# Attention into a two-layer perceptron: the intermediate laid out by features, then tokens

**Profile.** How to read it: one execution, slowest core, us unless ns; L and a number is a source line. 1 busy time by engine, 2 the same in 40 slices (tenths; PEclk the granted TensorE clock), 3 DMA queues, 4 the chain that set the end, 5 groups by cost and what they waited for, 6 DMA issues and landing times.

```text
span 1282.5 us, 26523 instructions
## 1 busy us (share of the span) xinstructions
PE 1248.8 (97%) x10104; PEld 1112.0 (87%) x10104; DVE 819.8 (64%) x1653; ACT 645.1 (50%) x1201; POOL 506.6 (39%) x576
## 2 busy tenths in 40 slices
PE   7899999999999989999999999998999999999998
PEld 6777777777777769999999999998999999999997
DVE  3778888788888868867677777774343434343433
ACT  3777777777777746534344443445432323232322
POOL 4677777777777447311111111126711111111110
PEclk7899999999999999999999999998999999999999
DMA  3324223322221123000000000003300000000000
GB/s 93 83 67 109 57 58 77 107 76 57 58 70 45 53 58 102 31 1 0 0 0 0 0 0 1 1 26 99 115 26 1 25 0 25 0 25 0 9 17 25
DMA packets 85919, 51.12 MB, mean 40 GB/s; under 512 B 40512, under 2 KB 75328, under 8 KB 85824
## 3 DMA queue, kind: packets, MB, share of 16 engines
q1 hardware_dynamic: 85824, 49.82, 14.4%
HBM read 45.09 MB, written 4.72 MB: 39 GB/s over the span
## 4 chain that ended last, share of the span: by engine, by line
PE 56%; DVE 3%; POOL 2%; ACT 1%; issue 1%; DMA 0%; SPq 0%; ACTq 0%; POOLq 0%; DVEq 0%
PE y_ps L1035 28%; PE h_ps L1012 28%; DVE act_out L1199 1%; POOL arg L989 1%; POOL w_in_late_lo L974 1%; DVE act_out L1192 1%; DVE act_out L1206 0%; POOL w_out_late_lo L974 0%; DVE act_out L1214 0%; ACT act_out L1102 0%; DMA stage<-in_moe_w_in_dram 0%; DVE arg L1181 0%; ACT g_hi L1119 0%; ACT x_hi L1156 0%; ACT w_in_late_hi L1146 0%
## 5 line engine op out<-in xcount | busy, mean ns | idle before, releaser
L1119 ACT ACTIVATE g_hi<-act_out 128x384 fp32r<-128x384 f32 x192 | 100.7, 525 | 253.7 <-DVE act_out L1214 214.2
L362 POOL TENSOR_SCALAR probs<-probs,exp_inv 128x1152 f32<-128x1152 f32 x144 | 175.2, 1229 | 111.9 <-DVE exp_inv L733 111.1
L1186 DVE TENSOR_SCALAR arg<-h_ps 128x384 f32<-128x384 f32 x96 | 53.5, 557 | 233.5 <-PE h_ps L1012 233.4
L743 DVE TENSOR_SCALAR_CACHE_REDUCE probs<-score_ps 128x1152 f32<-128x1152 f32 x128 | 168.7, 1355 | 48.7 <-PE score_ps L419 48.7
L673 ACT ACTIVATE probs<-probs,neg_max 128x1152 f32<-128x1152 f32 x144 | 181.1, 1257 | 27.1 <-DVE probs L743 22.4
L1012 PE MATMUL h_ps<-x_hi,w_in_late_lo 128*128 128x384 f32 x576 | 193.6, 336 | 0.0
L1012 PE MATMUL h_ps<-x_hi,w_in_late_hi 128*128 128x384 f32 x576 | 193.6, 336 | 0.0
L1012 PE MATMUL h_ps<-x_lo,w_in_late_hi 128*128 128x384 f32 x576 | 193.3, 336 | 0.0
L989 POOL TENSOR_SCALAR arg<-arg 128x384 f32<-128x384 f32 x96 | 63.1, 657 | 293.9 <-DVE arg L1181 293.9
L989 POOL TENSOR_SCALAR act_out<-act_out 128x384 f32<-128x384 f32 x96 | 51.5, 537 | 316.4 <-ACT act_out L1111 316.4
L437 PEld LDWEIGHTS ring_ps<-ident,probs 64*128 64x128 f32 x2592 | 129.4, 140 | 40.9 <-issue 25.5
(11 more groups left out here) (100 smaller groups left out, 2908.7 us busy)
## 6 DMA issues: line engine op xcount, KB each, us to landing
k_raw<-in_k_dram SPq DMA_DIRECT2D x32, 288.0 KB, 4.3
v_raw<-in_v_dram SPq DMA_DIRECT2D x32, 288.0 KB, 3.1
q_raw<-in_q_dram SPq DMA_DIRECT2D x32, 256.0 KB, 3.7
stage<-in_moe_w_in_dram SPq DMA_DIRECT2D x32, 256.0 KB, 3.1
stage<-in_moe_w_out_dram SPq DMA_DIRECT2D x32, 256.0 KB, 2.7
out_dram<-stage SPq DMA_DIRECT2D x12, 192.0 KB, 2.1
out_dram<-stage SPq DMA_DIRECT2D x12, 128.0 KB, 2.3
q_raw<-in_q_dram SPq DMA_DIRECT2D x32, 32.0 KB, 3.7
```

The source lines that it names most:

```text
L362: nc.gpsimd.tensor_scalar(probs[:, r, hd, :], probs[:, r, hd, :], exp_inv[:, r, hd:hd + 1], 1.0, ALU.mult, ALU.mult).then_inc(probs_made, 1)
L743: nc.vector.tensor_scalar(probs[:, r, hd, :], score_ps[:, at:at + S], -SCORE_SCALE, None, ALU.mult, ALU.min, accum_out=neg_max[:, r, hd:hd ...
```

**Starting point.**

| | before |
|---|---|
| time, median of 3 | 1283.71 us |
| profiled execution: its own time | 1284.29 us |
| its span in the profile | 1282.5 us |
| mean granted TensorE clock | 0.985 |
| TensorE matmuls busy | 1248.8 us (97%) |
| VectorE busy | 819.8 us (64%) |
| ScalarE busy | 645.1 us (50%) |
| GpSimd busy | 506.6 us (39%) |
| issue of one store on the sync engine, median | 0.35 us |
| a store from issue to landing, median | 2.1 us |
| TensorE's longest waits in the perceptron | 3.8 us (for ScalarE's copy of x), 3.6 us (for the low part of g) |
| DMA moved | 51.12 MB, mean 40 GB/s |

**Reference program.**

```
q_pool = q.reshape(B, H, S // 2, 2, D).mean(axis=3)
scores = q_pool @ k^T / sqrt(D)
attn = exp(scores - max) / (sum + 1e-9)
x = (attn @ v).transpose(0, 2, 1, 3).reshape(B * S // 2, H * D)
h = x @ w_in;  g = h * cos(h);                               x = g @ w_out
h = x @ w_in2; g = where(h > 0, h, exp(min(h, 0)) - 1);      out = g @ w_out2
```

**Change tried.**

`x_t` becomes `[P, DC, TOK]`, features outermost and then all 2304 tokens, instead of `[P, B, DC, SQ]`. A block is 384 tokens in a row. Where a pair's sums go, the index is worked out from batch and chunk. Each of the three result tiles of a block is then 128 rows in a row of the output, stored by one transfer of 256 KB; before, each block went out in six transfers of 192, 64, 128, 128, 64 and 192 KB. The rest of the kernel is as it was.

```diff
-        x_t = top.enter_context(nc.sbuf_tensor("x_t", [P, B, DC, SQ], f32))
-        x_flat = x_t[:, :, :, :].rearrange("p b c s -> p (b c s)")
+        x_t = top.enter_context(nc.sbuf_tensor("x_t", [P, DC, TOK], f32))
...
-                    to = x_flat[:, p * SQ + half * NV:p * SQ + (half + 1) * NV]
+                    b, c = divmod(p, DC)
+                    to = x_t[:, c, b * SQ + half * NV:b * SQ + (half + 1) * NV]
...
-                    for m, row, b, s, rows in PIECES:
+                    for m in range(OT):
...
-                        sp.dma_start(out_view[b, bass.ds(t * TPB + s, rows), :], stage[row:row + rows, m, :])\
+                        sp.dma_start(out[bass.ds(t * TB + m * P, P), :], stage[:, m, :])\
                             .then_inc(out_stored, 16)
...
-                    sp.wait_ge(out_stored, t * (16 * len(PIECES)) + 16 * len(PIECES))
+                    sp.wait_ge(out_stored, t * (16 * OT) + 16 * OT)
...
-                x = x_t[:, :, :, bass.ds(t * TPB, TPB)].rearrange("p b c s -> p c b s")
-                return (x, *(xs[:, :, :].rearrange("p c (b s) -> p c b s", b=B) for xs in x_split))
+                return (x_t[:, :, bass.ds(t * TB, TB)], *(xs[:, :, :] for xs in x_split))
...
-                        copy(x_t[:, :, m, bass.ds(t * TPB, TPB)],
-                             y_ps[:, m, 0:TB].rearrange("p (b s) -> p b s", b=B)).then_inc(taken, 1)
+                        copy(x_t[:, m, bass.ds(t * TB, TB)], y_ps[:, m, 0:TB]).then_inc(taken, 1)
```

More of the change, by code:

```diff
@@ L44, in attention_moe_kernel @@
     TB = 384
-    TH = TB // 2
     NBLK = TOK // TB
-    BPB = SQ // TH
     HR = 4
@@ L870, in attention_moe_kernel @@
             DVE_TILES = [OUT_TILES[layer] - ACT_TILES[layer] for layer in range(LAYERS)]
[L872 to L880, removed]
             SECOND = {j: [(0, j - FLAG)] for j in range(FLAG, FT)}
```

**Outcome.** Change in run time: -0.16%.

| | before | after |
|---|---|---|
| time, median | 1283.71 us (19 runs, 1282.31 to 1285.26) | 1281.75 us (19 runs, 1279.88 to 1283.28) |
| ratio, with its 95% interval | | 0.9984 (0.9977 to 0.9991) |
| profiled execution: its own time | 1284.29 us | 1282.24 us |
| its span | 1282.5 us | 1280.5 us |
| end of the last matmul to end of the span | 5.4 us | 3.4 us |

The kernel became faster by 0.16%, about 2.0 us (0.09 to 0.23% by the interval). The last matmul ends at 1277.08 us before and at 1277.06 us after, so the difference between the two profiles lies behind it.

What follows compares the result with a forecast made beforehand. The prediction took TensorE's matmuls to bound the perceptron, leaving only the end: up to 1.9 us from earlier issue, cut by landing 786 KB at 270 GB/s to about 1.0 us less, so 1282.7 us, range 1281.0 to 1284.2.

Steps and rivals of the forecast that it cites:

- TensorE sets the pace, and the layout changes no durations: Perceptron, 940 to 1277 us: TensorE busy for all 337 us; splits (0.51, 0.55 us) and copies (0.45 us) keep their durations.
- The last store can be issued near 1277.9 rather than 1279.8, up to 1.9 us less: Kernel's end: with three stores the last issue comes when VectorE's last copy ends, up to 1.9 us less.
- At 270 GB/s, 786 KB need 2.9 us from near 1277.9, so only 1.0 us is left: Kernel's end: bytes through at 1280.8, end near 1281.5 rather than 1282.5, about 1.0 us less.
- It then carries 256 KB rather than 64 KB: Kernel's end: the last store grows from 64 KB to 256 KB, right behind two others of that size.
- The sum of the forecast: Whole kernel: about 1.0 us less, giving 1282.7 us, which is 0.08%.
- The larger store or a shifted phase at the layer boundary could cost 1 to 2 us: Last store or layer boundary: costs exceed the issues saved, adding 1 to 2 us, near 1285.5 us; slower by over 0.2%: 0.06.
- The chances: Whole kernel: faster by over 0.2% 0.08, within 0.2% 0.86, slower by over 0.2% 0.06.

**Why the prediction was right in its direction and too small in its gain.**

The main cause of the measured gain is that stores are issued one behind the other on the sync engine, and both kernels end about 2.6 us after the last of them is issued. Six stores put the last issue 2.7 us behind the last matmul, three put it 0.9 us behind. The rest of the 2.0 us is that from the last issue to the end it took 2.7 us before and 2.55 us after. With the layout of before and three stores the tail, from the last matmul to the end, was 3.35 us; with the new layout and six stores it was 5.3 us.

- **"TensorE sets the pace, and the layout changes no durations."** Right. From the first high part of x to the last matmul's end it took 816.7 us before (460.38 to 1277.08) and 816.9 us after (460.20 to 1277.06). The copies of attention's sums took 454 ns in both, the high part 509 ns in both, and the low part 550 and 552 ns. With the new layout and six stores as before, the kernel measured 0.9997 of before (0.9988 to 1.0007), with a tail of 5.3 us against 5.4. So the layout alone gave nothing that these runs resolve.
- **"The last store can be issued near 1277.9 rather than 1279.8, up to 1.9 us less."** Right: the starts were 1277.95 and 1279.82 us, 1.87 us apart. With the old layout and three stores per block, at other places of the output, the tail was 3.35 us and the time 0.9988 of before (0.9978 to 0.9997).
- **"At 270 GB/s, 786 KB need 2.9 us from near 1277.9, so only 1.0 us is left."** This is the step that failed: the forecast put 3.6 us between the last issue and the end (1277.9 to 1281.5), and it took 2.55 us. Two things in it were off. The rate was worked out from 143 GB/s at a DMA share of 0.53, which is the rate of six small stores, and was carried over to three large ones. In slices of 0.25 us in which the engines were busy for nine tenths or more, they moved 188 to 311 GB/s with six stores and 344 to 393 GB/s with three. And all 786 KB were let start only with the last issue, although the first store had been issued at 1276.53: the bytes began to move between 1277.25 and 1277.5 and were through between 1279.5 and 1279.75, after some 2.3 us, and not at 1280.8. The forecast thus took 0.9 us of the 1.9 as given back, and nothing was given back. When each store carried 32 of its 128 rows, 590 KB less, the tail shrank from 3.4 to 2.9 us in one profile, not by the 2 us that a limit of 270 GB/s would give.
- **"It then carries 256 KB rather than 64 KB."** A misreading beside it: the last of the six stores had 96 rows, 192 KB. The last store grew by a third and not fourfold. The sum of the forecast did not use this size.
- **"The larger store or a shifted phase at the layer boundary could cost 1 to 2 us."** Neither happened. TensorE's longest wait at the layer boundary, for ScalarE's copy of x, is 3.8 us in both profiles.
- **The chances.** The gain of 0.16% is inside the 0.2% given as likeliest, and 1281.75 us inside the range of 1281.0 to 1284.2, but on its lower side by the step above.

The Trainium skill, "DMA: Bandwidth & Descriptors", section "Anatomy of one DMA — SWDGE (gpsimd) path", splits one transfer into a fixed part of about 2.0 us and a part at 436 GB/s, for transfers issued by GpSimd. By these figures a transfer of 64 KB would take 2.15 us and one of 256 KB 2.6 us, an estimate. The stores here are issued by the sync engine, and their median from issue to landing was 1.6 us at 64 KB and 2.0 us at 256 KB: it grows with size likewise, but is 0.55 to 0.6 us shorter, and the measured times hold here. To the end of the span it was 2.0 and 2.55 us, but size alone does not set this: 192 KB behind five smaller stores took 2.7 us. The section "Issuing engines are not separate DMA queues" says that issuing on several engines saves only the time of issuing, usually small beside the transfer. The trace agrees that issuing time is saved. With the last block outside the loop, the last issue began 1.93 us behind the last matmul on one queue and 1.24 us on two, and the tail went from 4.8 to 4.25 us. But in the tail of 5.4 us the six issues with the gaps between them, 3.59 us, were not small.

What stays open: the split of the time between the starts of two issues. Before, this time was 0.53 to 0.74 us, of which 0.31 to 0.51 us was the issue itself. The rest was about 0.2 us between two stores of the same tile and 0.27 to 0.43 us where the tile changed. With constant addresses, outside the loop, it fell to 0.38 to 0.64 us, while single issues grew to as much as 0.59 us. No run tells which part is the address and which the queue's own pace. Open too is why the engines moved fewer bytes while busy when the stores were small.

**What to carry to other kernels.**

Read a kernel's end as the start of the last store's issue plus the time it takes to land, and count all issues on that queue from the moment when the first result of the last block is ready, not only those of the last tile. Splitting stores costs only at the end: in the five blocks before the last, six stores instead of three cost nothing that shows (from the first high part of x to the last matmul it took 816.7 us with six and 816.9 us with three). Do not carry a rate of bytes that was read with small transfers over to large ones, and let the bytes of the earlier stores start when those are issued, not with the last.

**What the runs showed of the hardware.**

In the loop, the length of an issue went with the store's rows, but not in step with them: stores of 32, 96 and 128 rows took 0.31 to 0.37 us, those of 64 rows 0.47 to 0.51 us, in three kernels. That is one reason why four stores of 64 rows and one of 128 had a tail (5.2 us) almost as long as six mixed ones (5.3 and 5.4 us). Why 64 rows are dearer was not tried, and it is no fixed price by rows: in the last block outside the loop, with constant addresses, the issues took 0.33 and 0.42 us for 96 rows, 0.42 and 0.59 us for 32, and 0.49 and 0.59 us for 64.

The perceptron part is steady to 0.2 us over the profiles, but when it begins is not: the first high part of x starts at 458.30 us in one kernel and at 461.09 us in another that differ in their stores alone. By VectorE's first copy of attention's sums, at 49.0 and 51.8 us, the two are already that far apart. Before that, TensorE's granted clock moves between its levels of 2.4 and 1.2 GHz. In the stretch of 20 to 25 us it was 0.97 in the profile of the kernel with five stores, which begins at 458.30:

```profile
20.00:25.00 5.00, 3.23 (x44) 2.57 (x42) 3.69 (x8) 3.05 (x6) 3.78 (x3) 0.97 0.01 3
```

and 0.50 in the kernel before, which begins at 460.38, with 41 matmuls begun instead of 44 and more busy time:

```profile
20.00:25.00 5.00, 4.50 (x41) 4.27 (x42) 1.30 (x5) 2.31 (x5) 2.57 (x3) 0.50 0.02 3
```

That is a shift of 2 us, as large as the change measured here, in a part of the program that the edits of the stores do not touch. Whether the clock is its cause or only goes with it, no run tells. That the profiles of before and after had the same one to 0.2 us is chance; the 19 runs of each are what carries the 2.0 us.
